# Half of token mixing placed between the products of the first quad, residual adds one by one, tail weight splits on ScalarE and VectorE

## The edit

- Token tiles 8 to 15 (the second batch) are no longer done ahead of quad 0: tile 8 + m follows a product of quad 0, with its copy on ScalarE and its add on VectorE placed among the sums of the quad. The hidden tiles of the second batch now follow token tile 7 and use banks 6 and 7; the regions of `h1`, `w2`, `rH` and `rL` are interleaved so that what quad 0 writes does not overlie what these tiles read. The split of the second w1 block moves into quad 0.
- In quad 6 one block of the second product follows each product (before: two after each of the first three, none after the last two), and the residual adds of batch 0 are placed one by one between sums.
- The seven last weight splits (`TAIL`) go from GpSimd to ScalarE (high part) and VectorE (low part): three after quad 11, four in the first stage of the last layer, which is taken out of the loop on those two engines.

```diff
@@ -152,17 +152,20 @@
         ucL[1] = reg.take("ucL1", [P, NPROD, 2, GR], F32R)
         c12 = reg.take("c12", [P, GR])
         reg = Region(T0, TS)
-        rH = [reg.take(f"rH{i}", [P, 2, S], F32R) for i in range(2)]
-        rL = [reg.take(f"rL{i}", [P, 2, S], F32R) for i in range(2)]
+        rH, rL = [], []
+        for i in range(2):
+            rH.append(reg.take(f"rH{i}", [P, 2, S], F32R))
+            rL.append(reg.take(f"rL{i}", [P, 2, S], F32R))
         reg = Region(R0, RS)
         p1, u2, u3, c22 = [reg.take(name, [P, GR]) for name in ("p1", "u2", "u3", "c22")]
         u = at("u", [P, KT, B, SQ], U0)
-        reg = Region(H0, HS)
-        h1H = reg.take("h1H", [P, B, TT, DM], F32R)
-        h1L = reg.take("h1L", [P, B, TT, DM], F32R)
-        reg = Region(H0, HS)
-        w2H = [reg.take(f"w2H{i}", [P, WIDE], F32R) for i in range(2)]
-        w2L = [reg.take(f"w2L{i}", [P, WIDE], F32R) for i in range(2)]
+        reg, again = Region(H0, HS), Region(H0, HS)
+        h1H, h1L, w2H, w2L = [], [], [], []
+        for i in range(2):
+            h1H.append(reg.take(f"h1H{i}", [P, TT, DM], F32R))
+            h1L.append(reg.take(f"h1L{i}", [P, TT, DM], F32R))
+            w2H.append(again.take(f"w2H{i}", [P, WIDE], F32R))
...
@@ -306,31 +310,34 @@
         R11, R22, R21, R12 = range(1, 5)
 
 
-        U_AHEAD = ((0,), (1,), (2,), (3,), (4, 6), (5,))
-        T_AHEAD = ((3,), (4,), (6,), (5,))
+        U_AHEAD = ((), (0,), (1, 2), (3,), (4, 6), (5,))
+        T_AHEAD = ((), (3,), (4,), (6,), (5,))
 
         XR_AFTER = {1: (0, 1), 2: (2,), 3: (3,), 4: (4,)}
 
         MIXED_AFTER = {NQ - 3: (0, 1), NQ - 2: (2, 3), NQ - 1: (4,)}
...
-        SLOT2 += [("w2", n) for n in range(NFP + 3, NQ)]
+        SLOT2 = [("w2", n) for n in range(NFP + 2)]
+        SLOT2 += [("wk", 0), ("w2", NFP + 2), ("wk", 1), ("w2", NFP + 3), ("wv", 0)]
+        SLOT2 += [("w2", n) for n in range(NFP + 4, NQ)]
         TAIL = [("wk", 2), ("wv", 1), ("wk", 3), ("wv", 2), ("wv", 3), ("wr", 0), ("wr", 1)]
-        SPLIT_ORDER = SLOT2 + TAIL
-
-        def split_count(kind, n):
-
-            return SPLIT_ORDER.index((kind, n)) + 1
+
+        TAIL_FIRST, TAIL_AFTER = TAIL[0:3], {0: TAIL[3], 3: TAIL[4], 5: TAIL[5], 6: TAIL[6]}
...
-                return 2, 16 * (m + 1)
-            m -= len(SLOT2)
+            if (kind, n) in SLOT2:
+                return 2, 16 * (SLOT2.index((kind, n)) + 1)
+            m = TAIL.index((kind, n))
             return m % NSTG, 16 * ((len(SLOT2) if m % NSTG == 2 else NWT // 2 + NQ // 2) + m // NSTG + 1)
+
+        def wait_piece(engine, kind, n):
+
...
@@ -579,13 +588,15 @@
             pool.wait_ge(u_done, 2 * KT)
             for i in (4, 6, 5):
                 combine_u(0, i)
-            pool.wait_ge(tok2_done, NGR * KT)
-            pool.wait_ge(u_done, NGR * KT)
             for q in range(NQ):
                 if 1 <= q < NQ - 1:
                     sums_w1(q + 1)
+                if q < 2:
+                    pool.wait_ge(tok2_done, 2 * KT * (q + 1))
                 wait_second(pool, q - 2)
                 split("w2", q)
+                if q == 1:
+                    pool.wait_ge(u_done, NGR * KT)
                 if q < len(T_AHEAD):
                     for i in T_AHEAD[q]:
                         combine_u(1, i)
@@ -593,11 +604,6 @@
                     if SLOT2[n][0] != "w2" and SLOT2[n - 1] == ("w2", q):
                         pool.wait_ge(prod_done, NPROD * NFP)
                         split(*SLOT2[n])
-            pool.wait_ge(prod_done, NPROD * NQ)
-            for kind, n in TAIL:
-                if (kind, n) == ("wv", 1):
-                    pool.wait_ge(rl_done, 4 * NQ)
-                split(kind, n)
 
 
         @block.scalar
...
@@ -709,24 +715,33 @@
                     src = ucT[b][:, i - 3, :, :]
                 act.activation(ucH[b][:, i, :, :], src, ACT.Copy).then_inc(uh_done, 1)
 
+            def turn_out_x(n):
+                act.wait_ge(x_turned, n + 1)
+                act.activation(u_tile(n % KT, n // KT), bX[n % 2][:, 0:GR], ACT.Copy).then_inc(xt_done, 1)
+
+            def high_tail(kind, n):
+                slot, landed = stage_of(kind, n)
+                act.wait_ge(ld_w[slot], landed)
+                act.activation(split_dst(kind, n)[0], stg[slot][:, :], ACT.Copy).then_inc(tail_high, 1)
+
             act.wait_ge(av_done, NP * NG + 1)
-            for n in range(NGR * KT):
-                g, d = n // KT, n % KT
-                act.wait_ge(x_turned, n + 1)
-                act.activation(u_tile(d, g), bX[n % 2][:, 0:GR], ACT.Copy).then_inc(xt_done, 1)
-                if n == KT - 1:
+            for n in range(2 * KT):
+                turn_out_x(n)
+                if n == 3:
                     high_w1(0)
+                elif n == 5:
                     act.wait_ge(u_done, KT)
                     high_u(0, 0)
+                elif n == 6:
                     high_u(0, 1)
-                    high_w1(1)
-                    high_h1(2)
-                    high_h1(3)
-                if n == 2 * KT:
-                    act.wait_ge(u_done, 2 * KT)
-                if n - 2 * KT in (0, 1, 2, 4, 5):
-                    high_u(0, U_ORDER[(2, 3, 4, None, 5, 6)[n - 2 * KT]])
-            act.wait_ge(u_done, NGR * KT)
+            act.wait_ge(u_done, 2 * KT)
+            high_u(0, 2)
+            high_u(0, 3)
+            high_u(0, 4)
+            high_h1(2)
+            high_u(0, 6)
+            high_u(0, 5)
+            high_h1(3)
 
             def mixed(g, which, dst, steps=range(KT + 1)):
 
@@ -747,32 +762,48 @@
                 def high_r(n, f, half, src):
                     act.activation(rH[slot][:, f, half * GR:half * GR + GR], src, ACT.Relu).then_inc(rh_done, 1)
 
+                def turn_out(*tiles):
+                    if q == 0:
+                        for n in tiles:
+                            turn_out_x(2 * KT + n)
+
                 act.wait_ge(prod_done, done + P1)
                 act.activation(p1[:, :], bank[0][:, 0:GR], ACT.Copy).then_inc(p1_done, 1)
+                turn_out(0, 1)
                 act.wait_ge(prod_done, done + P2)
                 wait_second(act, q - 2)
                 high_r(R11, 0, 0, bank[0][:, 0:GR])
-                if 1 <= q < NQ - 1:
+                turn_out(2, 3)
+                if q < NQ - 1:
                     high_w1(q + 1)
                 act.wait_ge(sum_done, 5 * q + 3)
                 high_r(R22, 1, 1, c22[:, :])
+                turn_out(4)
                 act.wait_ge(sum_done, 5 * q + 4)
                 high_r(R21, 1, 0, c21[:, :])
+                turn_out(5)
                 if q < NFP:
                     for i in U_AHEAD[q]:
                         high_u(1, i)
                 act.wait_ge(sum_done, 5 * q + 5)
                 high_r(R12, 0, 1, c12[:, :])
+                turn_out(6, 7)
                 if q in MIXED_AFTER:
                     mixed(0, 0, xkH, MIXED_AFTER[q])
 
             for q in range(NQ):
+                if q == 1:
+                    act.wait_ge(u_done, NGR * KT)
                 if q == NQ - 3:
                     act.wait_ge(x2_done, 6)
                     act.wait_ge(init_dve, 6)
                 quad(q)
-
-            def last(g, more):
+            act.wait_ge(prod_done, NPROD * NQ)
+            act.wait_ge(rl_done, 4 * NQ)
+            for kind, n in TAIL_FIRST:
+                high_tail(kind, n)
+
+            def last(g, more, tail=False):
                 for f in range(FK):
                     act.wait_ge(wk_done, FK * g + f + 1)
                     act.activation(kr[f % 2][:, :], bank[f % 2][:, 0:GR], ACT.Relu).then_inc(kr_done, 1)
...
                                   ALU.subtract).then_inc(ul_done, 1)
 
-            for n in range(NGR * KT):
+            def add_x(n):
                 g, d = n // KT, n % KT
                 dve.wait_ge(xt_done, n + 1)
                 dve.wait_ge(tok2_done, n + 1)
                 dve.tensor_tensor(u_tile(d, g), bM[n % 2][:, 0:GR], u_tile(d, g), ALU.add).then_inc(u_done, 1)
-                if n == KT - 1:
+
+            def low_tail(kind, n):
+                hi, lo = split_dst(kind, n)
+                dve.wait_ge(tail_high, TAIL.index((kind, n)) + 1)
+                dve.tensor_tensor(lo, stg[stage_of(kind, n)[0]][:, :], hi.bitcast(F32),
+                                  ALU.subtract).then_inc(tail_split, 1)
+
+            for n in range(2 * KT):
+                add_x(n)
+                if n == 3:
                     low_w1(0, 0)
+                elif n == 4:
                     low_w1(0, 1)
+                elif n == 5:
                     low_u(0, 0)
+                elif n == 6:
                     low_u(0, 1)
-                    low_w1(1, 0)
-                    low_w1(1, 1)
-                    low_h1(2)
-                    low_h1(3)
-                if n - 2 * KT in (1, 2, 3, 5, 6):
-                    low_u(0, U_ORDER[(None, 2, 3, 4, None, 5, 6)[n - 2 * KT]])
+            low_u(0, 2)
```

(162 more changed lines are left out.)

5 lines of the change are left out of this document (3 added, 2 removed).

## What the kernel has to compute

```python
# attention: 8 heads of 64, local window of 16 plus 24 block summaries (max of k, mean of v)
x = softmax([masked q k^T, q k_sum^T + log(32)]) @ [v, v_sum]
# mixing layer
xt = x.transpose(0, 2, 1)
h = np.maximum(xt @ w_tok1, 0.0) @ w_tok2        # tokens: 768 -> 256 -> 768
u = x + h.transpose(0, 2, 1)
h2 = np.maximum(u @ w_ch1, 0.0) @ w_ch2          # channels: 512 -> 1536 -> 512
x = u + h2
# last layer
xk = mu_k * x + (1.0 - mu_k) * x_prev            # x_prev: one token earlier
xr = mu_r * x + (1.0 - mu_r) * x_prev
k = np.maximum(xk @ w_k, 0.0)                    # 512 -> 1024
out = sigmoid(xr @ w_r) * ((k * k) @ w_v)        # 1024 -> 512
```

## The kernel as it stood

| | before |
|---|---|
| time, median of 3 | 509.62 us |
| time of the profiled execution | 508.96 us |
| span of that execution | 507.1 us |
| TensorE matmuls busy | 472.7 us (93%) |
| VectorE busy | 288.6 us (57%) |
| ScalarE busy | 223.3 us (44%) |
| GpSimd busy | 184.9 us (36%) |
| mean granted clock of TensorE | 0.981 |

### Its profile

The page is one execution under the profiler, slowest core; times in us unless marked ns, Lnnn a source line. Parts: engine busy times, 40 slices in busy tenths (PEclk is TensorE's granted clock), DMA queues, the critical chain, the costliest instruction groups (busy, mean ns, idle before and its releaser), DMA issues.

```text
span 507.1 us, 8294 instructions
## 1 busy us (share of the span) xinstructions
PE 472.7 (93%) x2896; PEld 425.3 (84%) x2896; DVE 288.6 (57%) x654; ACT 223.3 (44%) x470; POOL 184.9 (36%) x163
## 2 busy tenths in 40 slices
PE   4788899999879999998799999998999999999996
PEld 4677778788879999897799999997889989989985
DVE  4688797486645553555656467578346355454521
ACT  3888797466222433422223343224355255353411
POOL 5454464256465444654745352595000000000000
PEclk9999899999989999999799999998999999999999
DMA  9899998110211212212223122130010001001001
GB/s 199 179 204 213 224 208 192 39 41 1 83 43 42 85 49 77 83 43 83 84 83 122 45 84 85 42 126 1 1 41 21 0 21 41 0 0 62 0 0 62
DMA packets 53466, 38.11 MB, mean 75 GB/s; under 512 B 21441, under 2 KB 45761, under 8 KB 53441
## 3 DMA queue, kind: packets, MB, share of 16 engines
q1 hardware_dynamic: 53440, 37.78, 29.1%
HBM read 33.43 MB, written 3.15 MB: 72 GB/s over the span
## 4 chain that ended last, share of the span: by engine, by line
PE 80%; DVE 6%; DMA 4%; issue 3%; ACT 3%; POOL 2%; SPq 2%; DVEq 0%; ACTq 0%; POOLq 0%
PE bank L1131 18%; PE bank L1132 18%; PE bank L1133 18%; PE bank L1264 13%; PE bank L1265 6%; DMA kn<-in_k_dram 3%; DMA v<-in_v_dram 2%; PE bank L1183 2%; PE bank L1161 1%; SPq L357 1%; PE bank L1113 1%; PE bank L1080 1%; PE bank L1202 1%; ACT e_sb L634 1%; DVE rL L1012 1%
## 5 line engine op out<-in xcount | busy, mean ns | idle before, releaser
L1131 PE MATMUL bank<-ucH,w1H 128*128 128x384 f32 x168 | 58.1, 346 | 9.8 <-DVE c L1007 9.6
L1132 PE MATMUL bank<-ucL,w1H 128*128 128x384 f32 x168 | 57.2, 341 | 0.0
L1133 PE MATMUL bank<-ucH,w1L 128*128 128x384 f32 x168 | 57.2, 340 | 0.0
L748 ACT ACTIVATE rH<-c 128x384 fp32r<-128x384 f32 x36 | 18.9, 526 | 76.5 <-DVE c L1007 76.5
L1131 PE MATMUL bank<-xkH,WkH 128*128 128x384 f32 x128 | 43.6, 341 | 2.0 <-DVE k L1056 2.0
L1131 PEld LDWEIGHTS bank<-ucH,w1H 128*128 128x128 f32 x168 | 32.4, 193 | 14.7 <-issue 11.4
L1133 PE MATMUL bank<-xkH,WkL 128*128 128x384 f32 x128 | 43.8, 342 | 0.0
L1132 PE MATMUL bank<-xkL,WkH 128*128 128x384 f32 x128 | 43.6, 341 | 0.0
L1056 DVE SCALAR_TENSOR_TENSOR k<-bank,kr 128x384 f32<-128x384 f32 x32 | 17.8, 555 | 36.4 <-ACT kr L778 36.4
L1264 PE MATMUL bank<-rL,w2H 128*128 128x512 f32 x96 | 38.1, 397 | 0.0
L1264 PE MATMUL bank<-rH,w2L 128*128 128x512 f32 x96 | 38.1, 397 | 0.0
(11 more groups left out here) (142 smaller groups left out, 1264.5 us busy)
## 6 DMA issues: line engine op xcount, KB each, us to landing
stg<-in_moe_w_ch_dram SPq DMA_DIRECT2D x24, 512.0 KB, 3.4
vw<-in_v_dram SPq DMA_DIRECT2D x16, 240.0 KB, 4.4
kn<-in_k_dram SPq DMA_DIRECT2D x16, 192.0 KB, 3.6
qn<-in_q_dram SPq DMA_DIRECT2D x16, 192.0 KB, 3.7
v<-in_v_dram SPq DMA_DIRECT2D x16, 192.0 KB, 4.4
out_dram<-o_sb SPq DMA_DIRECT2D x12, 256.0 KB, 2.0
stg<-in_moe_w_k_dram SPq DMA_DIRECT2D x4, 512.0 KB, 3.2
stg<-in_moe_w_v_dram SPq DMA_DIRECT2D x4, 512.0 KB, 3.2
```

Source lines behind the costliest of these rows:

```text
L748: act.activation(rH[slot][:, f, half * GR:half * GR + GR], src, ACT.Relu).then_inc(rh_done, 1)
L1131: pe.matmul(dst, wH, mH, start=start, stop=False, **more)
L1132: pe.matmul(dst, wH, mL, start=False, stop=False, **more)
L1133: return pe.matmul(dst, wL, mH, start=False, stop=stop, **more)
```

## A guess before measuring

TensorE was taken to bound the kernel, losing time at three waits for VectorE with half clock behind. Gains of 4 us (first quad), 6 (change of batch) and 2 (tail) took 12 us off 509.6: 498 us, range 491.5 to 503.5.

## Timing with the edit

Faster: a run takes 1.1% less time than it did.

| | before | after |
|---|---|---|
| time, median of 15 runs each | 508.04 us (504.93 to 512.02) | 502.55 us (500.43 to 505.04) |
| span of the profiled execution | 507.1 us | 501.9 us |
| TensorE matmuls busy | 472.7 us | 471.2 us |
| VectorE / ScalarE busy | 288.6 / 223.3 us | 292.4 / 223.0 us |
| GpSimd busy | 184.9 us | 163.9 us |

The ratio after to before is 0.9894, with a 95% interval of 0.9863 to 0.9924: 1.1% faster, about half of the 12 us that were forecast.

What follows compares the result with a forecast made beforehand.

Steps and rivals of the forecast that it cites:

- What bounds the kernel: Whole kernel: TensorE, busy nearly throughout, sets the end; the rest is lost at three waits for VectorE, then half clock.
- Change of batch: Quad 6: second-product blocks after each product and later residual adds fill about 7 us lost there; a gain of 6 us.
- Tail: Start of last layer: without GpSimd VectorE's operations get shorter, against seven more low splits of about 1.2 us; gain 2 us.
- First quad: Quad 0: eight token tiles (11 us of TensorE work) cover VectorE's chain; 2 to 3 us new idle time, gain 4 us.
- The strongest case on the other side: First quad: queues make TensorE wait 1 us at nearly every token tile, clock falls; gives back some 14 us, about 512 us.

## Afterwards

### Why the prediction was right, and where half of the gain went

The direction and the range (491.5 to 503.5 us) held; the size did not: 12 us forecast, 5.5 us measured. The main cause of the measured gain is the change of batch with the tail splits: from quad 6 on (a quad is seven products of the first channel product; at quad 6 the batch changes) the kernel took 9.3 us less. The main cause of the missing gain is the token part, half of token mixing placed between the products of quad 0. It was forecast at 4 us of gain and cost 2 to 3 us by trace, because TensorE waits 5.8 us at token tile 8 (the first that was moved) for the low part of a hidden tile and then runs some 4 us at half clock. Put ahead of the quad again, with the rest of the change kept, these tiles gave 499.65 us in place of 502.55.

That the time fell inside the range owes something to luck. It lies 1 us below the upper end, and the range was counted from a time before of 509.6 us, which 15 runs put at 508.04 us: 5.5 us off 509.6 would be 504.1 us, outside. The tail, 1.8 us better than its term, also hid a part of the 6 to 7 us that were missing in the token part.

- **What bounds the kernel.** That TensorE sets the end and loses time at three places, each a wait for VectorE with a slow clock behind, was right. TensorE was busy 472.7 us before and 471.2 after.
- **Change of batch, forecast 6 us.** Right. The stretch from quad 6 to the last layer fell from 111.0 to 105.5 us, and undoing this part alone brought back 4 us of idle time and a clock of 0.55 behind it, and raised the time from 502.55 to 507.23 us. What moved is not VectorE's work, which is as full there as it was, but its place: fewer residual adds stand ahead of the sums that TensorE waits for, and TensorE has blocks of the second product to do meanwhile. The two were undone together, so their shares are not known.
- **Tail, forecast 2 us.** Right mechanism, too small a term: it was worth 3.8 us in the last layer (171.7 to 167.9), and with GpSimd's splits put back the time was 507.17 us. The forecast set seven low splits of about 1.2 us against it as a cost; they do take 1.23 us each, but on VectorE they fell into slack.
- **First quad, forecast 4 us of gain with 2 to 3 us of new idle time.** This step failed, in size and in sign. The place had been named: the second hidden tile's low part stands behind GpSimd's three combinations, "about 1.7 us each". But those were not what the wait was made of. The last combination took 2.56 us (those of its form took 2.03 us on average before the change, not 1.7) and was done at 121.4 us, before the wait began at 121.8 us; through all of the wait VectorE was at work, on the three low parts of u that also stand ahead, and they took 6.7 us together, where one alone takes 0.95. The forecast gave these no price. The wait became 5.8 us. With the same work ordered so that the hidden tiles' low parts come first, the time fell to 497.03 us, and the stretch from the first token copy to quad 2 took 56.5 us, 4.8 less than before the change: about the gain that had been forecast. With the order kept and only GpSimd's next split held back, so that the three low parts took 3.7 us, the time was 499.28 us.
- **The clock was left out of that term.** Behind the wait the granted clock was 0.50 from 126 to 130 us and 0.56 to 132 us: matmuls of 384 columns began 0.32 us apart instead of 0.17 until 131.8 us, about 2 us lost. The strongest case on the other side had this mechanism, but put it at nearly every token tile; from token tile 9 on there was little idle time.
- **A cost that the forecast did not see.** Two of the blocks of `u` for the next batch moved into quad 2, and VectorE makes their low parts ahead of the sum that frees the bank for the next quad. Quad 2 went from 15.6 to 16.8 us, with a wait of 0.9 us, as quad 4 had before the change with its two blocks. With the low parts behind the sum both took 15.6 or 15.7 us.

The terms as measured by trace add up: +0.9 us in attention (which is the same work, and took 97 to 103.5 us in the traces of this study), +1.8 and +1.3 us in the token part and quads 2 to 5, -5.5 us from quad 6 on, -3.8 us in the last layer, -5.2 us in all but for rounding. With both orders mended (the hidden tiles' low parts ahead, those of u for the next batch behind the last sum) the kernel took 493.03 us, 3.1% below the kernel before; without the token part it then took 496.19 us, so the part is worth about 3 us once the order is right.

### What to carry to other kernels

When work is moved to fill an engine's idle time, walk through the queues of the helping engines in program order, and ask of each item that the filled-in work waits for what now stands ahead of it. Put the operation that the busiest engine wants next first, and the rest behind it: here two such moves (the low parts of the hidden tiles forward, those of the next batch's blocks of u back), with no work saved, were worth 9.5 us, more than the change itself. Take the length of an operation from rows in which the same neighbours are busy, not from its mean, and where a wait is as long as those behind which the clock fell here (1.9 to 5.8 us), add what the clock then costs.

### What the runs showed of the hardware

VectorE's subtractions and mixes with both inputs in SBUF took longer beside GpSimd's operations: a low part of u took 0.95 us alone, three in a row 6.7 us beside GpSimd and 3.7 us with GpSimd still for most of that time; a low part of the last layer's squares 0.56 us alone and 2.73 us beside GpSimd. GpSimd's combinations of u, 1.7 to 2.0 us on average before the change, took up to 2.56 us in the kernel after. Operations with one input in a bank kept their length beside GpSimd (squares 0.54 and 0.55 us, hidden tile's low part 0.68 us). The Trainium skill, page "SBUF — State Buffer", section "SBUF: two separate sides", says that VectorE and GpSimd share a port pair and that an operation with two SBUF inputs and one of GpSimd that reads SBUF exclude each other for a whole instruction; these rows agree with it.

TensorE's clock stayed at 1.00 behind the 1.0 us wait at token tile 8 that was left with the hidden tiles' low parts ahead, and behind the waits of 0.9 us on sums in the kernel after. It fell to 0.50, that is from 2.4 to 1.2 GHz, behind the wait of 5.8 us in the kernel after and that of 2.8 us with GpSimd's split held back. It also fell behind a wait of 2.0 us at the start of the last layer before the change (0.77 in 346 to 350 us) and behind one of 1.9 us in quad 0 with the token tiles ahead of it again and the low parts of u behind the last sum (0.50 in 140 to 142 us). Behind the 5.8 us wait it cost about 2 us.
